# Two engines issue the first loads, the first keys get PSUM banks of their own, and v comes in eight transfers a unit

## The diff under test

1. ACT issues the first `ident`, k (two transfers), `vm` (two) and the part of `att` with masks and block-mean matrix, ahead of its other work. SP issues the first q, half of v, second q, the other half of v, second k, second `vm`, and then the rest of `att` with the small tables (so their semaphore goes to 80).
2. The first unit's k is turned into banks 4 and 5 (`k_turns(0)`), and its block means go to bank 6 (`mean_turns(0)`). `turn_k(0)` no longer waits for the copies of q, and the wait at L660 is gone. Other units are as before.
3. v of each unit comes in eight transfers: the two end tiles of a piece are one transfer.
4. POOL zeroes the four places of `vw` before it sums the first unit's parts, and `zeros` after it has spread the first means; TensorE's wait for zeroing at the first products goes from 8 to 7.

```diff
@@ -229,6 +229,15 @@
         vmean = [ps[:, 1, 2 * P:3 * P], ps[:, 1, 3 * P:4 * P]]
+        def k_turns(unit):
+            return turned if unit else ps[:, 4:6, :].rearrange("p a b -> p (a b)")
+        def mean_turns(unit, s):
+            return vmean[s] if unit else ps[:, 6, 0:P]
         L0 = P
         L_RANK = L0 + TJ // 2 * KD * E
         L_AFTER = L_RANK + GT * E
@@ -319,21 +328,24 @@
-            def load_v(unit, s):
+            def load_v(unit, s, pieces=(0, 1)):
                 wait(sp, pv_done, TQ * (unit - 1))
                 src = v_v[unit]
                 def piece(cols, rows, hh, first):
                     n = rows.stop - rows.start
-                    for t in (0, TQ - 1):
-                        sp.dma_start(vw[rows, s, t, cols], src[KEY0[t] + first:KEY0[t] + first + n, hh]).then_inc(v_in[s], 16)
+                    edge = src[first:first + n, hh]
+                    ends = bass.AP(edge.tensor, edge.offset, [list(edge.ap[0]), [KEY0[TQ - 1] * edge.ap[0][0], 2], list(edge.ap[1])])
+                    sp.dma_start(vw[rows, s, 0:TQ:TQ - 1, cols], ends).then_inc(v_in[s], 16)
                     span = src[KEY0[1] + first:KEY0[1] + first + (TQ - 2) * P, hh].rearrange("(t p) d -> p t d", p=P)
                     sp.dma_start(vw[rows, s, 1:TQ - 1, cols], span[0:n]).then_inc(v_in[s], 16)
-                piece(slice(0, D), slice(0, P), 0, 0)
-                piece(slice(D, 2 * D), slice(0, KEYS - P), 0, P)
-                piece(slice(2 * D, 3 * D), slice(D, P), 1, 0)
-                piece(slice(3 * D, 4 * D), slice(0, KEYS - D), 1, D)
+                if 0 in pieces:
+                    piece(slice(0, D), slice(0, P), 0, 0)
+                    piece(slice(D, 2 * D), slice(0, KEYS - P), 0, P)
+                if 1 in pieces:
+                    piece(slice(2 * D, 3 * D), slice(D, P), 1, 0)
+                    piece(slice(3 * D, 4 * D), slice(0, KEYS - D), 1, D)
             def load_vm(unit, s):
                 wait(sp, means_done, unit - 1)
@@ -341,14 +353,12 @@
                     sp.dma_start(vm[:, s, hh, :], v_v[unit][:, hh].rearrange("(p k) d -> p (k d)", p=PARTS)).then_inc(vm_in[s], 16)
             load_q(0)
-            sp.dma_start(ident[:], t_ident).then_inc(ident_in, 16)
-            load_k(0)
-            sp.dma_start(att[:], t_att).then_inc(att_in, 16)
-            load_vm(0, 0)
+            load_v(0, 0, (0,))
             load_q(1)
-            load_v(0, 0)
+            load_v(0, 0, (1,))
             load_k(1)
             load_vm(1, 1)
+            sp.dma_start(att[:, A_LOW:NATT], t_att[:, A_LOW:NATT]).then_inc(small_in, 16)
             sp.dma_start(tab[:], t_small).then_inc(small_in, 16)
             sp.dma_start(wg[:], w_gate.rearrange("(k p) e -> p k e", p=P)).then_inc(small_in, 16)
             sp.dma_start(mb[:], modality_bias.partition_broadcast(P)).then_inc(small_in, 16)
@@ -450,13 +460,13 @@
                                           vsum[rows, s, n * D:(n + 1) * D].unsqueeze(1).broadcast_to([NB, TQ, D])).then_inc(means_spread, 1)
                     pool.wait_ge(means_spread, 2 * unit + n + 1)
-            sum_parts(0, 0)
             for n, (rows, col) in enumerate(((slice(0, D), 2 * D), (slice(D, P), D), (slice(32, D), D), (slice(MEAN_B, P), 3 * D))):
                 nc.gpsimd.memset(vw[rows, :, :, col:col + D], 0.0).then_inc(zero_filled, 1)
                 pool.wait_ge(zero_filled, 4 + n)
+            sum_parts(0, 0)
+            spread_means(0, 0)
             nc.gpsimd.memset(zeros[:], 0.0).then_inc(zero_filled, 1)
             pool.wait_ge(zero_filled, 8)
-            spread_means(0, 0)
             sum_parts(1, 1)
             sum_parts(2, 0)
             spread_means(1, 1)
@@ -478,8 +488,7 @@
                 pool.wait_ge(bias_step, steps[0])
             G = nc.gpsimd
-            pool.wait_ge(small_in, 64)
-            pool.wait_ge(att_in, 16)
+            pool.wait_ge(small_in, 80)
             chain(G.tensor_copy(mod[:, 1, :], midw[:, :, 0]))
             chain(G.tensor_scalar(mod[:, 0, :], mod[:, 1, :], -1.0, 1.0, ALU.mult, ALU.add))
             for m in range(2):
@@ -565,16 +574,16 @@
             def turn_k(unit):
                 pe.wait_ge(k_in, 32 * (unit + 1))
-                pe.wait_ge(q_copied, 2 * (unit + 1))
+                wait(pe, q_copied, 2 * (unit + 1) if unit else 0)
                 wait(pe, means_copied, unit)
                 for t in range(TQ):
-                    last = pe.transpose(turned[:, t * P:(t + 1) * P], kn[:, t].rearrange("p h d -> p (h d)"), ident[:])
+                    last = pe.transpose(k_turns(unit)[:, t * P:(t + 1) * P], kn[:, t].rearrange("p h d -> p (h d)"), ident[:])
                 last.then_inc(k_turned, 1)
             def block_means(unit, s):
                 pe.wait_ge(vm_summed, unit + 1)
-                mm(vmean[s], att[0:PARTS, A_MEAN:A_MEAN + P], vm[:, s, :, 0:D], start=True, stop=True).then_inc(means_done, 1)
+                mm(mean_turns(unit, s), att[0:PARTS, A_MEAN:A_MEAN + P], vm[:, s, :, 0:D], start=True, stop=True).then_inc(means_done, 1)
             low, ones = rb[:, 0, :], rb[:, 1, :]
@@ -637,7 +646,7 @@
                     ranks(0)
                 if n >= 6:
                     if n == 6:
-                        pe.wait_ge(small_in, 64)
+                        pe.wait_ge(small_in, 80)
                     r = n - 6
                     mm(logits_at(r), pT[:, (n - 3) % 2, 3 * P:4 * P], wg[:, r // TQ % KD, :], start=True, stop=True).then_inc(logits_done, 1)
@@ -646,10 +655,10 @@
                     tt, b = r % TQ, (r // TQ) % 2
                     if tt == 0:
                         of = r // TQ
-                        pe.wait_ge(v_in[b], 16 * 2 * TQ * (of // 2 + 1))
+                        pe.wait_ge(v_in[b], 16 * 8 * (of // 2 + 1))
                         pe.wait_ge(means_spread, 2 * (of + 1))
                         if n == 3:
-                            pe.wait_ge(zero_filled, 8)
+                            pe.wait_ge(zero_filled, 7)
                     o = ps[:, 6 + r % 2, 0:2 * D]
                     mm(o, pT[:, r % 2, P:2 * P], vw[:, b, tt, D:3 * D], start=True, stop=False)
                     mm(o[:, 0:D], pT[:, r % 2, 0:P], vw[:, b, tt, 0:D], start=False, stop=False)
@@ -657,7 +666,6 @@
                 if n == 1:
                     pe.wait_ge(att_in, 16)
-                    pe.wait_ge(q_copied, 4)
                     block_means(0, 0)
                 if unit + 1 < NSTEP // TQ:
                     if t == 0:
@@ -857,13 +865,20 @@
         @block.scalar
         def _(act):
+            act.dma_start(ident[:], t_ident).then_inc(ident_in, 16)
+            for hh in range(2):
+                act.dma_start(kn[:, :, hh, :], k.rearrange("b (hp hh) (t p) d -> (b hp) hh p t d", hh=2, t=TQ)[0, hh]).then_inc(k_in, 16)
+            for hh in range(2):
+                act.dma_start(vm[:, 0, hh, :], v[0, hh].rearrange("(p k) d -> p (k d)", p=PARTS)).then_inc(vm_in[0], 16)
+            act.dma_start(att[:, 0:A_LOW], t_att[:, 0:A_LOW]).then_inc(att_in, 16)
             def copy_k(unit, s, piece):
                 hh, bank = piece % 2, piece // 2
                 rows, cols = slice(hh * D, (hh + 1) * D), slice(bank * 512, min(bank * 512 + 512, S))
                 act.wait_ge(k_turned, unit + 1)
                 if piece == 2:
                     act.wait_ge(blocks_maxed, 2 * unit + 1)
-                nc.scalar.copy(kT[rows, s, hh, cols], turned[rows, cols]).then_inc(k_copied, 1)
+                nc.scalar.copy(kT[rows, s, hh, cols], k_turns(unit)[rows, cols]).then_inc(k_copied, 1)
             def step(n):
                 t, unit = n % TQ, n // TQ
@@ -1083,7 +1098,7 @@
                     dve.wait_ge(k_copied, 4 * unit + 2)
                 lo, hi = bank * 512, min(bank * 512 + 512, S)
                 V.tensor_reduce(ksum[:, lo // BLOCK:hi // BLOCK],
-                                turned[:, lo:hi].rearrange("q (n w) -> q n w", w=BLOCK),
+                                k_turns(unit)[:, lo:hi].rearrange("q (n w) -> q n w", w=BLOCK),
                                 AX, ALU.max).then_inc(blocks_maxed, 1)
             def copy_ksum(unit, s):
@@ -1095,7 +1110,7 @@
             def copy_means(unit, s):
                 dve.wait_ge(means_done, unit + 1)
                 wait(dve, means_spread, 2 * (unit - 1))
-                V.tensor_copy(vsum[:, s, :], vmean[s]).then_inc(means_copied, 1)
+                V.tensor_copy(vsum[:, s, :], mean_turns(unit, s)).then_inc(means_copied, 1)
             def scale(r):
```

## What the kernel has to compute

```python
# attention: q, k, v are (B=2, H=8, S=768, D=64), float32
k_sum = k.reshape(B, H, nb, 32, D).max(axis=3)      # nb = 24 blocks of 32 keys
v_sum = v.reshape(B, H, nb, 32, D).mean(axis=3)
scores_l = scale * q @ k.T                          # kept where |i - j| < 16
scores_s = scale * q @ k_sum.T + log(32)
a = softmax(concat(scores_l masked, scores_s))
x = a @ concat(v, v_sum)
# mixture of experts: 1536 tokens of 512, 8 experts, the best one for each token
x[mask] = gate * (relu(x[mask] @ w1[e]) @ w2[e])
# gated layer: g = x @ w_gate; out = (silu(g) * (x @ w_val)) @ w_out, inner width 1536
```

## Baseline

| what | value |
|---|---|
| median of three runs | 634.64 us (633.01 to 634.74) |
| the profiled execution | 631.88 us |
| its span, first to last instruction | 630.1 us |
| TensorE busy (PE) | 597.8 us, 95% |
| VectorE (DVE), ScalarE (ACT), GpSimd (POOL) busy | 263.0, 223.5, 105.7 us |
| mean granted TensorE clock | 0.984 |
| share of TensorE in the chain that ended last | 89% |

### Profiler output for the unedited kernel

The page is one execution under the profiler, slowest core; times in us unless marked ns, Lnnn a source line. Parts: engine busy times, 40 slices in busy tenths (PEclk is TensorE's granted clock), DMA queues, the critical chain, the costliest instruction groups (busy, mean ns, idle before and its releaser), DMA issues.

```text
span 630.1 us, 10260 instructions
## 1 busy us (share of the span) xinstructions
PE 597.8 (95%) x3089; PEld 503.0 (80%) x3090; DVE 263.0 (42%) x734; ACT 223.5 (35%) x505; POOL 105.7 (17%) x130
## 2 busy tenths in 40 slices
PE   4999999968799999999989999999999999999994
PEld 3899999856588888888868888888888888888883
DVE  3666677757352263221357544323332223333200
ACT  2677777923342351221344333212111112222100
POOL 5562235064510002000000000013000002000001
PEclk9899999989799999999989999999999999999998
DMA  6788667605763073111145433001000001000000
GB/s 160 160 248 202 177 166 232 186 35 182 180 179 113 33 233 100 50 35 49 33 151 166 118 118 100 35 17 68 17 1 1 0 1 67 2 0 1 1 33 33
DMA packets 75540, 57.97 MB, mean 92 GB/s; under 512 B 47200, under 2 KB 59760, under 8 KB 75504
## 3 DMA queue, kind: packets, MB, share of 16 engines
q1 hardware_dynamic: 67552, 39.14, 22.7%
q0 software_dynamic: 3632, 10.51, 4.6%
q10 hardware_dynamic: 4320, 7.87, 4.2%
HBM read 43.33 MB, written 14.17 MB: 91 GB/s over the span
## 4 chain that ended last, share of the span: by engine, by line
PE 89%; DMA 3%; DVE 3%; SPq 1%; issue 1%; ACT 0%; DVEq 0%; POOL 0%; ACTq 0%
PE ps L803 10%; PE ps L805 10%; PE ps L804 10%; PE ps L613 4%; PE ps L723 4%; PE ps L725 4%; PE ps L724 4%; PE ps L819 3%; PE ps L821 3%; PE ps L820 3%; PE ps L698 3%; PE ps L697 3%; PE ps L696 3%; PE ps L625 3%; PE ps L654 2%; PE ps L838 2%
## 5 line engine op out<-in xcount | busy, mean ns | idle before, releaser
L803 PE MATMUL ps<-x2T,wm 128*128 128x512 f32 x288 | 112.8, 392 | 2.0 <-issue 2.0
L805 PE MATMUL ps<-x2T,wm 128*128 128x512 f32 x288 | 112.8, 392 | 0.0
L804 PE MATMUL ps<-x2T,wm 128*128 128x512 f32 x288 | 112.6, 391 | 0.0
L803 PEld LDWEIGHTS ps<-x2T,wm 128*128 128x128 f32 x288 | 54.5, 189 | 13.8 <-issue 2.4
L804 PEld LDWEIGHTS ps<-x2T,wm 128*128 128x128 f32 x288 | 54.5, 189 | 11.4
L805 PEld LDWEIGHTS ps<-x2T,wm 128*128 128x128 f32 x288 | 54.3, 189 | 11.3
L1472 DVE TENSOR_TENSOR sg<-sg,ps 128x512 f32<-128x512 f32 x36 | 24.7, 687 | 77.4 <-ACT sg L1040 72.9
L696 PE MATMUL ps<-wx,xT 128*128 (+1 forms) x112 | 46.3, 414 | 3.6 <-DVE xT L1240 3.6
L1040 ACT ACTIVATE sg<-ps 128x512 f32<-128x512 f32 x36 | 21.5, 598 | 77.9 <-PE ps L805 77.9
L546 POOL DMA_INDIRECT out_dram<-x2in,token x12 | 11.7, 974 | 214.4 <-DVE x2in L1488 199.0
L535 POOL TENSOR_TENSOR x2in<-x2in,sorted__53 128x512 f32<-128x512 f32 x12 | 13.4, 1117 | 200.6 <-DMA x2in<-y_sorted 200.0
(11 more groups left out here) (197 smaller groups left out, 1132.2 us busy)
## 6 DMA issues: line engine op xcount, KB each, us to landing
raw<-in_moe_w_dram SPq DMA_DIRECT2D x24, 512.0 KB, 5.3
x_in_slots<-zeros POOLq DMA_DIRECT2D x16, 256.0 KB, 4.1
xin<-x_in_slots ACTq DMA_DIRECT2D x16, 256.0 KB, 2.7
y_sorted<-ysb ACTq DMA_DIRECT2D x14, 256.0 KB, 2.1
qn<-in_q_dram SPq DMA_DIRECT2D x16, 192.0 KB, 3.6
kn<-in_k_dram SPq DMA_DIRECT2D x16, 192.0 KB, 3.2
vm<-in_v_dram SPq DMA_DIRECT2D x16, 192.0 KB, 3.6
raw<-in_moe_w_gate_dram SPq DMA_DIRECT2D x12, 256.0 KB, 3.0
```

Source lines behind the costliest of these rows:

```text
L803: mm(o, hi, xh, start=(kk == 0), stop=False)
L804: mm(o, hi, xl, start=False, stop=False)
L805: last = mm(o, lo, xh, start=False, stop=(kk == KD - 1))
```

## A guess before measuring

The moment TensorE becomes busy without a gap was taken as the bound. Terms 0.4 + 2.0 + 1.8 - 0.4 = 3.8 us off the median of 634.64 gave 630.8 us, range 629.0 to 634.4.

## On the chip

Run time went down by 0.56%.

The changed kernel takes 628.59 us in the median of 13 runs (625.62 to 631.53), against 633.27 us for the kernel before in 13 runs of the same comparison (629.73 to 634.74). The ratio is 0.9944 with an interval of 0.9923 to 0.9965; a later comparison of the same two gave 0.9936 (0.9900 to 0.9971). So it is faster by about 0.6%, 3.5 to 4 us. The forecast was 3.8 us off the 634.64 of the first three runs, 630.8; the ratio applied to that same 634.64 gives 631.1. The two medians lie 4.7 us apart; the ratio, which comes with an interval, is the figure used here. The ratios leave out three slow executions of 682, 1542 and 3269 us, one each of three kernels of the experiments.

A forecast was written before the change was run, and what follows sets the result against it.

The forecast's parts named there:

- A: First q and k at the kernel's start: with ACT issuing k, its turn ends 0.4 us earlier (0.07 to 1.67).
- B: From 15.23 us to the turn of the second k: no L660 wait, k issued earlier; gain 2.02 us.
- C: Lower clock level from 18.7 to 22.2 us goes with the idle stretches before it; gain 1.76 us, at least 0.
- D: Up to the end of step 5: ACT's four k copies may come last; loss 0.4 us, bounds 0 and 1.
- turns k directly behind q: Sign expected at the kernel's start: TensorE starts between 4.2 and 5.8 us, then turns first k right after q.
- E: POOL's new order and the mask table at the start: nothing, or 0.5 us if the mask lands late.
- F: Eight instead of twelve v transfers for units 1 to 7: nothing while they land in time, tightest at unit 2.
- transfer rival: Full transfer queues make q, k and second q land late at the start; 632.5 or 633.5 us; chance 0.1.
- The slower one (late v): v lands after a unit's first product, TensorE idles once in each of seven units; 636.6 us; chance 0.04.

## Review

### Why the prediction was right, and where its terms were off

The direction, the size and the two main mechanisms hold: 3.8 us were forecast, 3.5 to 4 measured by the ratios and 3.8 to 4.5 at the mark (26.75 and 26.65 less 22.24 to 22.85). By its steps, against the first pair of profiles:

| stretch | before | after | gained | forecast |
|---|---|---|---|---|
| to the end of the first k turn | 8.92 | 8.87 | 0.05 | 0.4 (A) |
| from there to the end of step 1's scores | 6.31 | 5.50 | 0.81 | 0 |
| from there to the turn of the second k | 3.45 | 1.35 | 2.10 | 2.0 (B) |
| from there to the mark | 8.07 | 6.58 | 1.49 | 1.4 (C less D) |
| sum | 26.75 | 22.30 | 4.45 | 3.8 |

**A was too large.** TensorE began at 4.75, within the bounds of 4.2 to 5.8. But the first k landed at 7.27, just beyond the latest value of 7.1, and "turns k directly behind q" failed: the worst case of the step, k turned by 8.85, is what came (8.87), and the 0.4 chosen above it did not. The cause is in the step's own words, "SP's and ACT's bytes alternate": v's first half shares the full transfer engines with k. The run with v behind the second q shows it (turn at 6.15). Own banks took away the wait for q's copy, and the data took its place. That k is not worth much anyway is what the run with own banks alone says: 1.2 us earlier at the first k, nothing at the mark, though there the second k was late.

**The stretch that was costed at nothing gave 0.8.** Two causes. The copies of the block maxima took 0.62 instead of 0.87 us (last section), and the scores of step 1 ran partly at the upper level, 0.87 instead of 1.27. The second is where the clock happened to rise: the second profile of the changed kernel lacks it, with a mark 0.55 later. That is luck for this pair of profiles; with the other ones the start gives 3.8 to 4.5 us. Whether the change also moves the rise on average is not shown.

**B was right to a tenth**, in size and mechanism, for the first pair of profiles: second k issued at 9.87 (9.9 forecast), L586 without idle time, and the turn 2.96 us earlier. In the second profile of the kernel before the second k was not what held the turn; the lower level and the wait at L660 were. What the prediction didn't say is that its two halves don't add: the wait at L660 was worth nothing while k was late, and by the marks 2.1 us once it was early; of these 2.1 only 1.1 are the wait's own idle time. Of the rest, 0.74 us lie behind the turn, where `den` falls into POOL's add and ACT's copies of k come late by it.

**C and D were right in sum, but not each for itself.** C took the lower level from 18.7 to 22.2 as a fall that the idle stretches had caused. The first profile and the one with own banks alone are in line with that: in both the upper level was there, a wait for the second k followed, and the granted clock fell to 0.50. In the second profile the kernel before had no such fall; it was still waiting for its first rise, and the mark was the same within 0.1 us. So the 1.76 us are not a fixed cost of the gaps. D put ACT's lateness down to ACT having little to spare. What ACT takes back is 0.19 us in the changed kernel and 0.63 with shared banks, with the wait put back (second profile) and with SP and k first, and the step that decides between them stands ahead of ACT: whether DVE's `den` falls into POOL's add, which the prediction did not have. Its bounds, 0 to 1, were wide enough for that.

**E and F** were right: block means did not wait for POOL, and no kernel with the new loads, twelve or eight transfers, has idle TensorE time between 28 and 112 us. F overlooked only that the kernel before can lose 0.6 us there (49.62 above). Of the rivals, the transfer rival was right on the first k and wrong on the rest. The slower one (late v) shows in no profile with eight transfers. The rule of the Trainium skill (DMA: Bandwidth & Descriptors, Issuing engines are not separate DMA queues), by which several issuers save only issuing time, was right for the first k: its second transfer was 4.9 to 5.7 us in flight from ACT beside SP's v, against 4.0 at the most from SP alone in the earlier trace rows. What the second k shows is that issuing time can be the whole of it: twelve transfers of 8 to 128 KB took SP 7.4 us to issue.

The range was wide for a good reason that the prediction only half named: after the mark the same code took from 599.1 (twelve v) to 604.9 us (wait put back) in these profiles, above all by one transfer that was 8.49 to 11.82 us in flight and the clock's level behind it. Nothing in the changes bears on it.

What stays open: what decides when the clock first rises and whether a gap delays it, what the removed wait is worth beyond single profiles, and whether any of the kernels at 0.992 to 0.996 is better than the changed one. Their intervals overlap, and the marks of the best (22.08) and of the changed kernel (22.24 to 22.85) lie within what the clock moves.

### What to carry to other kernels

When the busiest engine is full from some moment on, only that moment counts: find the last arrival before it and what stands ahead of it in its issuer's queue, since many small transfers cost their issuer more than their bytes cost the transfer engines (here 7.4 us of issuing for 480 KB, which at the 225 GB/s of the earlier trace rows are some 2 us, an estimate). A wait removed ahead of a later wait gives nothing, and a wait removed behind it can give more than its idle time; test them together before you judge either. When an engine comes late by more than its own work explains, follow the chain back: a DVE instruction of 0.17 us can take 1.1 when it starts inside a long POOL instruction. Issuing early from a second engine moves the issue, not the bytes, and what is issued alongside delays what is wanted first.

### What the runs showed of the hardware

**A small DVE instruction that starts inside a POOL add ends with the add.** The two copies of 64 x 24 values between tiles in SBUF took 0.38 us where POOL was idle and up to 1.42 us where a POOL add of 96 x 512 had just begun. The timeline with own banks only has the copies ahead of POOL's three adds:

```profile
9.79 0.38 DVE L1098 COPY kT<-ksum 64x24 f32<-64x24 f32 x2
...
11.18 2.59 POOL L442 TENSOR_TENSOR vm<-vm 96x512 f32<-96x512 f32 x3 [7.38 <-DMA vm<-in_v_dram]
```

The second profile of the kernel before has them beside the adds:

```profile
10.58 2.60 POOL L436 TENSOR_TENSOR vm<-vm 96x512 f32<-96x512 f32 x3 [6.78 <-DMA vm<-in_v_dram]
10.88 1.19 DVE L1093 COPY kT<-ksum 64x24 f32<-64x24 f32 x2
```

In the kernel with SP alone and k first, POOL began at 9.68 and the copies at 9.75, and one of the two copies took 1.217 us against 0.175 for the other. POOL's three adds are of 512, 256 and 128 columns, and the first took 1.251 us alone: it ended at 10.93, the stretched copy at 10.97. It is so each time: in the first 30 us of all 14 profiles every one of these copies and every `den` that took more than 0.19 us ended 0.02 to 0.04 us after the POOL instruction in which it began. The Trainium skill, SBUF — State Buffer, Who interferes with whom, has it that DVE and GpSimd share one pair of SBUF ports, and that a DVE copy or `tensor_scalar` in a mode that uses both of DVE's ports waits until GpSimd's whole instruction is over; the rows agree, in that the stretched instruction ends with POOL's. No run here took POOL's add away to prove it. These copies stand between the first k and the first scores on the blocks, so where POOL's sums fall in time moves the start by up to a microsecond.

**The clock's first rise varies in one and the same kernel.** The same changed kernel showed durations of the upper level (2.4 GHz) from about 13.7 us in two profiles and from 15.4 in one; with the wait put back they were there at 15.67, behind the gap, in one and from about 20 in the other. The granted clock is given as 1.00 in all these rows up to the first recorded fall, though six transposes took 1.49 to 1.54 us there and 0.82 to 0.88 behind the rise, so before that only durations tell the level.
